# Two routed expert layers after a long convolution: the second routing replaced by running ranks, units of 512 tokens

**Trace summary.** The page is one execution under the profiler, slowest core; times in us unless marked ns, Lnnn a source line. Parts: engine busy times, 40 slices in busy tenths (PEclk is TensorE's granted clock), DMA queues, the critical chain, the costliest instruction groups (busy, mean ns, idle before and its releaser), DMA issues. The chain is left out here.

```text
span 2361.7 us, 55985 instructions
## 1 busy us (share of the span) xinstructions
PE 2230.4 (94%) x15678; PEld 2075.8 (88%) x15678; DVE 1851.1 (78%) x4187; ACT 1233.8 (52%) x2380; POOL 1638.6 (69%) x1677
## 2 busy tenths in 40 slices
PE   7999999999998984899999999995789999999998
PEld 5888888888886984799999999995789999999997
DVE  3888888888887669777777777777977777777775
ACT  2111111111110226877777777774777787878775
POOL 1999999999997123267666676764127777777775
PEclk8999999999999556999999999998899999999999
DMA  3111111111110224011111111114101111111111
GB/s 105 45 53 50 47 53 50 48 52 50 53 50 25 89 111 142 11 38 38 43 40 43 41 40 43 38 43 139 26 15 42 41 42 43 40 42 43 41 42 27
DMA packets 95450, 119.44 MB, mean 51 GB/s; under 512 B 14640, under 2 KB 81203, under 8 KB 95284
## 3 DMA queue, kind: packets, MB, share of 16 engines
q1 hardware_dynamic: 76788, 81.72, 11.5%
q0 software_dynamic: 18624, 37.30, 6.3%
HBM read 82.41 MB, written 37.46 MB: 51 GB/s over the span
## 5 line engine op out<-in xcount | busy, mean ns | idle before, releaser
L322 ACT ACTIVATE uparts<-us 128x540 fp32r<-128x540 f32 x64 | 41.9, 654 | 589.2 <-PE bank L351 463.8
L1044 POOL DMA_INDIRECT out<-orow,idx x194 | 257.2, 1326 | 101.0 <-issue 56.9
L1034 POOL DMA_INDIRECT xg_a<-token_rows,pick x194 | 200.1, 1031 | 161.9 <-issue 109.5
L1010 POOL TENSOR_TENSOR w2s_a<-w_whole,w2s_a 128x1024 fp32r<-128x1024 f32 x97 | 233.6, 2409 | 110.0 <-DVE w2s_a L1186 108.8
L1034 POOL DMA_INDIRECT xg_b<-slot_rows,pick x194 | 190.4, 981 | 147.2 <-SPq L1013 80.9
L1201 DVE SCALAR_TENSOR_TENSOR ht_a<-bank,ht_a 128x512 fp32r<-128x512 f32 x388 | 249.1, 683 | 52.6 <-ACT ht_a L1162 52.6
L1201 DVE SCALAR_TENSOR_TENSOR ht_b<-bank,ht_b 128x512 fp32r<-128x512 f32 x388 | 248.7, 683 | 0.7 <-ACT ht_b L1162 0.6
L414 DVE TENSOR_TENSOR tmp<-bank,consts 90x512 f32<-90x512 f32 (+1 forms) x320 | 197.0, 616 | 51.2 <-POOL yb L498 38.2
L1077 PE MATMUL bank<-ht_a,w2s_a 128*128 128x256 f32 x776 | 228.1, 294 | 0.0
L1077 PE MATMUL bank<-ht_b,w2s_b 128*128 128x256 f32 x776 | 227.2, 293 | 0.0
L497 POOL TENSOR_TENSOR side<-tmp 90x256 f32<-90x256 f32 (+1 forms) x320 | 212.3, 664 | 18.0 <-DVE tmp L416 13.5
(11 more groups left out here) (193 smaller groups left out, 7396.6 us busy)
## 6 DMA issues: line engine op xcount, KB each, us to landing
slot_rows<-srow SPq DMA_DIRECT2D x49, 258.0 KB, 3.1
us<-xc SPq DMA_DIRECT2D x64, 180.0 KB, 2.4
vs<-vc SPq DMA_DIRECT2D x64, 180.0 KB, 2.3
xe<-xc SPq DMA_DIRECT2D x64, 180.0 KB, 2.3
token_rows<-arow SPq DMA_DIRECT2D x18, 640.0 KB, 2.9
raw_a<-w1a SPq DMA_DIRECT2D x8, 512.0 KB, 7.4
w_whole<-w2a SPq DMA_DIRECT2D x8, 512.0 KB, 7.5
raw_b<-w1b SPq DMA_DIRECT2D x8, 512.0 KB, 7.5
```

The costliest lines, as they stand in the source:

```text
L322: nc.scalar.activation(uparts[:, r, 0].rearrange("p s n -> p (s n)"), us[:, r].rearrange("p s n -> p (s n)"), ACT.Copy).then_inc(u_hi, 1)
L1010: ops.tensor_tensor(w2s[:, r, 1, :], w2_whole[:, bass.ds(at, FF)], w2s[:, r, 0, :].bitcast(F32), ALU.subtract).then_inc(w2_staged, 1)
L1034: nc.gpsimd.indirect_dma_start(xg[:, 2 * r + c, :], None, source, bass.IndirectOffsetOnAxis(ap=pick[:, 2 * g + c:2 * g + c + 1].bitcast(U3 ...
L1044: nc.gpsimd.indirect_dma_start(target, bass.IndirectOffsetOnAxis(ap=idx2[:, 2 * r + c:2 * r + c + 1].bitcast(U32), axis=0), orow[:, 2 * r ...
```

**Old kernel.**

- time, median of 3 runs: 2364.37 us (2363.88 to 2365.56)
- profiled execution, its own time: 2363.83 us
- its span: 2361.7 us
- TensorE (PE) busy: 2230.4 us, 94%
- VectorE (DVE) busy: 1851.1 us, 78%
- ScalarE (ACT) busy: 1233.8 us, 52%
- GpSimd (POOL) busy: 1638.6 us, 69%
- TensorE's granted clock, mean: 0.95

**Reference program.**

```python
y = irfft(rfft(x * v, n=2 * S) * rfft(h_filt, n=2 * S))[:, :S]      # S = 11456, two batches
x = (x * y).reshape(22912, 128)
# first mixture
e = argmax(x @ w_gate, axis=1)                                      # 8 experts
x = softmax(x @ w_gate)[n, e] * (maximum(x @ w1[e], 0) @ w2[e])     # w1[e]: 128 x 1024, w2[e]: 1024 x 128
# second mixture, weights and gates of its own
e = argmax(x @ w_gate, axis=1)
out = softmax(x @ w_gate)[n, e] * sigmoid(x @ w_output_gate)[n, e] * (maximum(x @ w1[e], 0) @ w2[e])
```

**Change tried.** The second routing is gone. While the first mixture runs, VectorE works out each result row's next expert and its rank among that expert's rows so far (a running count per expert, with two small matmuls for each set of 512 rows), in fourteen small steps spread over the slots of the loop. GpSimd scatters the rows, unscaled and with gate and target token beside them, to that expert's region in DRAM. The second mixture reads a unit as consecutive rows of a region with one plain DMA and scatters the results to their tokens, now scaled by the gate in `keep_rows`. Before it starts, 256 padding rows are written behind each region, and the unit list is worked out from the counts.

A unit is now 512 tokens where an expert has them ("quad", 41 units) and 256 otherwise ("single", 15 units); the sum of rows stays 97 times 256. Layers 1 and 2 alternate in slots of one PSUM bank. In the first mixture GpSimd gathers, splits w2 and scatters; ScalarE stages both weights. In the second the weights are loaded whole and split unit by unit by ScalarE and VectorE; their load starts when the first mixture has staged its last weights.

```diff
--- before.py
+++ after.py
+QUADS = (-(-NTOK // 256) - E) // 2
+SINGLES = PAIRS_FILLED - 2 * QUADS
+UNITS = QUADS + SINGLES
...
-        for tag, nq, source, target, w1, w2 in (("a", QA, token_rows, slot_rows, w1a, w2a),
-                                                ("b", Q, slot_rows, out, w1b, w2b)):
-            route(nc, sem, sb, Space(nc, behind_weights), tag, nq, bank, const, sconst, member, pick, dest,
-                  expert_at, weights, w1, w2)
-            mixture(nc, sem, sb, Space(nc, behind_weights), tag, bank, weights, const, gate_s, member, pick,
-                    dest, expert_at, source, target)
+        route(nc, sem, sb, Space(nc, behind_weights), bank, const, sconst, member, pick, dest, skip, run, expert_at_a,
+              weights, w1a, w2a)
+        filled = mixture_a(nc, sem, sb, Space(nc, behind_weights), bank, weights, next_weights, w1b, w2b, const, sconst,
+                           gate_s, pick, dest, skip, expert_at_a, run, token_rows, regions)
+        mixture_b(nc, sem, sb, Space(nc, behind_weights), bank, next_weights, const, run, expert_at_b, row_at, tail_at,
+                  filled, regions, out)
...
+def mixture_a(...):
...
+            sp.wait_ge(w1_staged, 2 * UNITS)
+            sp.wait_ge(w2_staged, UNITS)
+            w1_next, w2_next = next_weights
+            for k in range(E):
+                sp.dma_start(w1_next[:, k * FF:(k + 1) * FF], w1b[k]).then_inc(next_in, 16)
+                sp.dma_start(w2_next[:, k * FF:(k + 1) * FF].rearrange("p (c d) -> p c d", d=D),
+                             w2b[k].rearrange("(c p) d -> p c d", p=P)).then_inc(next_in, 16)
...
+            def scatter(m):
+                k = m % 3
+                pool.wait_ge(placed, m + 1)
+                pool.sem_inc(issued, 1)
+                for c in range(tiles_in_set(m)):
+                    nc.gpsimd.indirect_dma_start(
+                        regions, bass.IndirectOffsetOnAxis(ap=place[:, k, c:c + 1].bitcast(U32), axis=0),
+                        srow[:, k, c, 0:W], None, bounds_check=NULL - 1, oob_is_err=False,
+                    ).then_inc(rows_out[k], 16)
+
+            def split_w2(u):
+                at = expert(pool, u)
+                pool.wait_ge(w2_hi, u + 1)
+                pool.sem_inc(issued, 1)
+                nc.gpsimd.tensor_tensor(w2s[:, u % 2, 1, :], w2_whole[:, bass.ds(at, FF)],
+                                        w2s[:, u % 2, 0, :].bitcast(F32), ALU.subtract).then_inc(w2_staged, 1)
+
+            gather(0)
+            gather(1)
+            for s, (i, g) in enumerate(SLOTS):
+                if g == 0 and i + 2 < UNITS:
+                    gather(i + 2)
+                if g == 2 and i < UNITS:
+                    split_w2(i)
+                for m in sets_at(s, 14):
+                    scatter(m)
...
+            def layer1(u, g):
...
+                wait(pe, hid_lo, groups_before(u) + g - 3)
+                per = 8 // groups_of(u)
+                n = 512 // per
+                for h in range(per):
+                    f = g * per + h
+                    mm = product(bank[:, g % 4, h * n:(h + 1) * n], [w1s[:, r, a, f * P:(f + 1) * P] for a in range(2)],
+                                 [xt[:, r, a, 0:n] for a in range(2)], True, True)
+                mm.then_inc(hid_done, 1)
...
+            for s, (i, g) in enumerate(SLOTS):
+                if i < UNITS:
+                    layer1(i, g)
+                if 1 <= i <= UNITS:
+                    per = groups_of(i - 1) // groups_of(i)
+                    for k in range(g * per, (g + 1) * per):
+                        layer2(i - 1, k)
+                if g == 0 and i + 1 < UNITS:
+                    turn(i + 1)
+                if g == 1 and 0 <= i - 2 < UNITS:
+                    turn_rows(i - 2)
+                for m in sets_at(s, 9):
+                    rank(m, min(i + 2, UNITS))
...
+def mixture_b(...):
...
+            for e in range(E):
+                at = sp.value_load(tail_at[0:1, e:e + 1], min_val=0, max_val=NULL - 256)
+                sp.dma_start(regions[bass.ds(at, 256), :].rearrange("(c p) d -> p c d", p=P),
+                             const("padding").unsqueeze(1).broadcast_to([P, 2, W])).then_inc(tails_out, 16)
...
+            for u in range(UNITS):
+                k, n = u % 4, tiles_of(u)
+                if u >= 4:
+                    sp.wait_ge(rows_out[k], done_in(k, u - 4))
+                at = sp.value_load(row_at[0:1, u:u + 1], min_val=0, max_val=NULL if n == 2 else NULL - 512)
+                sp.dma_start(xg[:, 4 * k:4 * k + n, :],
+                             regions[bass.ds(at, n * P), :].rearrange("(c p) d -> p c d", p=P)).then_inc(rows_in[k], 16)
...
+            for u in range(UNITS):
+                pool.wait_ge(rows_kept, u + 1)
+                pool.sem_inc(issued, 1)
+                for c in range(tiles_of(u)):
+                    nc.gpsimd.indirect_dma_start(
+                        out, bass.IndirectOffsetOnAxis(ap=xg[:, 4 * (u % 4) + c, 0:1].bitcast(U32), axis=0),
+                        orow[:, 4 * (u % 2) + c, :], None, bounds_check=NTOK - 1, oob_is_err=False,
+                    ).then_inc(rows_out[u % 4], 16)
```

More of the change, by code:

```diff
@@ L904, in _ @@
             link(ins)
+            per_expert = {k: e8[k][:, :].unsqueeze(1).broadcast_to([P, nq, E]) for k in ("more", "offset")}
+            link(V.scalar_tensor_tensor(mine, slots, 0.0, per_expert["more"], ALU.is_ge, ALU.mult))
+            link(V.tensor_tensor(shift, mine, per_expert["offset"], ALU.add))
+            link(V.tensor_tensor(slots, slots, shift, ALU.add))
             link(V.tensor_tensor(mine, slots, member[:, 0:nq, :], ALU.mult))
@@ L937, in _ @@
             V.tensor_copy(pick[:, :], at)
[L938 to L953, removed]
+            far, late = cols["slot_f"], cols["row_f"]
@@ new lines, in tiles_of, with first_tile, groups_of, groups_before @@
+def tiles_of(u):
+    return 4 if u < QUADS else 2
+def first_tile(u):
+    return 4 * min(u, QUADS) + 2 * max(u - QUADS, 0)
+def groups_of(i):
+    return 8 if i < QUADS else 4
+def groups_before(u):
+    return 8 * min(u, QUADS) + 4 * max(u - QUADS, 0)
+def set_of(u):
+    return u if u < QUADS else QUADS + (u - QUADS) // 2
+def place_in_set(u):
+    return 0 if u < QUADS else 2 * ((u - QUADS) % 2)
+def closer_of(m):
+    return m if m < QUADS else min(QUADS + 2 * (m - QUADS) + 1, UNITS - 1)
@@ new lines, in past_ends @@
+def past_ends(V, e8, cmp, const):
+    for lo, hi, ends in ((0, QUADS, "quad_ends"), (QUADS, UNITS, "single_ends")):
+        n = hi - lo
+        ins = V.tensor_tensor(cmp[:, lo:hi, :], const("iota_q")[:, 0:n].unsqueeze(2).broadcast_to([P, n, E]),
+                              e8[ends][:, :].unsqueeze(1).broadcast_to([P, n, E]), ALU.is_ge)
+    return ins
+UNIT_COLS = ("eight1", "pairs", "quads", "quad_ends", "quad_starts", "until", "since", "taken", "singles",
+             "single_ends", "single_starts")
@@ L954, in mixture, with mixture_a @@
+def mixture_a(nc, sem, sb, stack, bank, weights, next_weights, w1b, w2b, const, sconst, gate_s, pick, dest, skip,
+              expert_at, run, source, regions):
     w1_parts, w2_whole = weights
     names = ("turned", "x_hi", "x_kept", "w1_staged", "w2_hi", "w2_staged", "hid_done", "hid_hi", "hid_lo",
[L956 to L960, removed]
@@ L980, in mixture @@
[L980 to L998, removed]
@@ L1000, in expert @@
[L1000 to L1011, removed]
+             "hid_read", "y_kept", "rows_turned", "rows_kept", "shifted", "exped", "selected", "sig", "scanned",
@@ new lines, in mixture_a @@
+    xg = sb("xg_a", [P, 8, D], stack=stack)
+    xt = sb("xt_a", [P, 2, 2, 512], F32R, stack=stack)
+    w1s = sb("w1s_a", [P, 2, 2, FF], F32R, stack=stack)
+    w2s = sb("w2s_a", [P, 2, 2, FF], F32R, stack=stack)
+    ht = sb("ht_a", [P, 2, FC * 512], F32R, stack=stack)
+    yt = sb("yt_a", [P, 2, 512], stack=stack)
+    TURNED = D + 2 * E
+    srow = sb("srow", [P, 3, 4, 2 + TURNED], stack=stack)
+    ident_gates = sb("ident_gates", [P, TURNED], stack=stack)
+    t8 = {k: sb(f"{k}_a", [P, 2, 4, E], stack=stack) for k in ("sh", "ex", "eq2", "one", "z1", "slots", "mine")}
@@ new lines, in mixture_a, with sets_at @@
+    t4 = {k: sb(f"{k}_a", [P, 2, 4], stack=stack) for k in ("mx", "mx2", "sum", "sum2", "zsel", "exz", "den", "rank")}
+    member = sb("member_a", [P, 2, E, 4], BF16, stack=stack)
+    upto = sb("upto_a", [P, 2, E, 4], BF16, stack=stack)
+    before = sb("before_a", [P, 2, E], stack=stack)
+    place = sb("place_a", [P, 3, 4], I32, stack=stack)
+    STEPS = UNITS + 5
+    SLOTS = slots_of(STEPS)
+    CLOSED = [SLOTS.index((closer_of(m) + 2, 1)) for m in range(SETS)]
+    def sets_at(s, after):
+        return [m for m in range(SETS) if CLOSED[m] + after == s]
@@ L1028, in _, with gather @@
         @block.gpsimd
         def _(pool):
-            def gather(g, half, r):
-                wait(pool, x_kept, g - 1)
+            def gather(u):
+                r = u % 2
```

(216 more changed lines are left out.)

505 lines of the change are left out of this document (335 added, 170 removed).

**Predicted.** TensorE was taken to bound both mixtures before, with GpSimd becoming the first mixture's bound after the change. Terms of -48 us (second mixture) and -33 us (stretch before it) sum to -81 us: 2283 us, range 2235 to 2330.

**Effect.** Change in run time: +24.6%.

The changed kernel takes 2945.14 us (2939.71 to 2948.96), against 2364.12 us for the kernel before beside it: 1.2456 times as long, interval 1.2435 to 1.2478. The change made the kernel 581 us slower.

A forecast was written before the change was run, and what follows sets the result against it.

The forecast's parts named there:

- That term: Second mixture: a 512-token unit saves about 48 times 0.025 us, 1.2 us; 41 of them give -48 us.
- slower outcome: First mixture: GpSimd's scatter wait for fourteen placement steps isn't hidden; 16.5 us per 512-token unit, 107 us more, 2390 us; chance of slower 0.11.
- A matmul of 512 columns: Second mixture: 0.107 us of a 256-column matmul's 0.12 is columns, so 0.21 to 0.22 us was expected for 512.
- GpSimd's list as the bound: First mixture: four gathers, four scatters and one w2 split take about 13.9 us per 512-token unit; TensorE would need some 11.3.
- the fill: First mixture: about 10 us added to the time of 41 large and 15 small units, giving near 705 us.
- the -33 us for the stretch to the second mixture: First gather to the second mixture: 753 us before; 705 plus about 15 for padding writes, unit list and first rows, 720 after.

**Why the prediction was wrong.**

The forecast was 2283 us, 81 less than before; the changed kernel takes 2945 us, 581 more.

**The cause.** In the second mixture the load of a unit's rows waits until the scatter of the unit four places earlier has landed, since gate and target token stay in the row buffer until then. That unit is scaled in the middle of the step just before the one at whose start TensorE turns the loaded rows, so half a step, some 5.9 us (half of 11.8), has to cover scaling, four scatter issues, the scatter's landing (2.25 us), the load's issue and its landing (2.80 us): 11.1 us. TensorE then stands still for 7 us in each 512-token unit, and runs at half clock for about 5 us after it. One more buffer for a unit's rows (with the tiles moved in SBUF to make room) brings the time from 2945 to 2453 us; eight buffers bring 2453 us too; four buffers with the tiles moved alone leave it at 2948 us. So 492 of the 581 us are this ring. Of the other 89 us or so, about 51 lie ahead of the second mixture and 37 in it.

**The step that failed.** "A 512-token unit saves about 48 times 0.025 us, 1.2 us; 41 of them give -48 us." That term prices a unit of the second mixture by TensorE's matmuls alone, and puts every wait there at nothing. The new wait for a buffer's scatter stood in the diff and was not walked through from step to step; the slower outcome that the forecast did name looked for a wait in the first mixture alone, on GpSimd for VectorE's placement of the rows. Measured, the second mixture went from 616 to 1147 us.

**The size of the same term.** A matmul of 512 columns was taken at 0.21 to 0.22 us. With five row buffers and a second accumulator bank, so that neither wait is left, a unit takes 11.80 us, and 12.37 us was the pace of two units of 256 before: 0.57 us gained, not 1.2. With 48 matmuls and eight turns of 0.11 us, 11.80 us leaves 0.2275 us for a matmul of 512, and 12.37 us leaves 0.1197 us for one of 256: 13 to 14 ns above columns over 2.4 GHz in either. At half clock there is no such extra (0.43 and 0.21 us). The forecast let the extra vanish with the longer matmul. The Trainium skill, page "TensorE: Matmul & The Clock Gate", section "Wait — 56ns, not 53.3ns?", has a fixed cost per matmul that shows at the full clock alone; the traces agree in kind, but its 2.5 ns are 13 to 14 ns for these float32r products, and the measurement decides. The small units were left at their old price: in that run the 256-token units follow each other at about 7.5 us, against 6.19 before, so 15 of them give back some 20 of the 23 us that 41 large ones gain. TensorE waited there for the split of w2 (10.8 us in 14 waits); what makes the rest is not shown.

**What was not seen at all.** Running the two layers in alternate slots puts the last sums of one unit just ahead of the first of the next in one PSUM bank, where the kernel before had all of layer 1 between them. With five row buffers TensorE stood idle 0.60 us in each unit for that; a second bank made a unit 0.86 us shorter and took 32 us off the time.

**First mixture.** The forecast had GpSimd's list as the bound: four gathers, four scatters and one w2 split, 13.9 us for a 512-token unit. Measured were 14.1, but that agreement is in part luck. The list itself took 12.3 us (a scatter with its issue was priced at 1.5 us, where the 1.34 and 0.30 us it was taken from add up to 1.64, and took 1.3), and 1.75 us more went into the wait for VectorE's placement, the wait on which the forecast built its slower outcome. That wait and GpSimd's w2 split hang together: while the split ran, one small operation of the placement took 1.90 us on VectorE in place of 0.18, and TensorE waited 1.3 us for the split. With the split moved to VectorE (on top of five row buffers) GpSimd's list was 2.4 us shorter, but a unit only 0.75 us: the list was the bound by that much and no more, with TensorE close behind. Two other terms were too small. The 256-token units were priced at 8.2 us from GpSimd's list alone and took about 10.9: there GpSimd waited 3 to 5 us for the placement of a set, and TensorE up to 3.7 us for GpSimd's split; which of them started the delay is not shown. And the fill was put at about 10 us, where 17 us passed from the first gather to the first split, and 29 from the last split to the end of the last scatter. From the first gather to the last scatter the stage took 773 us, not 705, and from there to the first load of rows of the second mixture 20 us, not 15. So the -33 us for the stretch to the second mixture became +40, after 11 us more ahead of the first gather, in the first routing, which the forecast put at nothing.

**What stays.** With five buffers and two accumulator banks the kernel is still 2.3% slower than before. The two stretches of that run: the second mixture's first layer 1 begins 54 us later than before, and the second mixture takes 8 us more. Dropping the second routing did free time (121.5 us lay between the first mixture's last main matmuls, near 1624, and 1745.5; now some 46 us, from 1750 to 1796), but the first mixture's loop, from its first gather to those matmuls, grew by more than that, from about 637 to about 753 us. How much of this growth GpSimd's scatters make is not shown, as a first mixture without them was not tried; moving the w2 split from GpSimd to VectorE won 42 us back. That move and the second bank were not run together; if their gains add up, the estimate is 2380 us, still above the 2364 of before.

**What to carry to other kernels.**

Where a buffer is held from a load until a store made from it has landed, walk once round: name the step at which unit u is needed, the step at which unit u-n gives its buffer back, and put the whole trip (store issue, landing, load issue, landing) into the difference; here half a step stood against 11 us, and one more buffer was worth 492 us. A wait that four generations of buffers seem to make remote can be half a step away when the pipeline holds a unit for three and a half of them. When every engine idles in a stretch, follow the chain until the same instruction comes back, and move one operation in it: if the time moves by about that amount for each lap, it is a ring (here 2.86 us a lap where 3.5 were moved).

**What the runs showed of the hardware.**

- The two transfers of the lap took 2.25 us (the last 128-row scatter of GpSimd, 64 KB, issue to landing) and 2.80 us (a 260 KB load issued by SyncE). The Trainium skill, page "DMA: Bandwidth & Descriptors", section "Anatomy of one DMA — SWDGE (gpsimd) path", gives about 2.0 us for a DMA issued by GpSimd plus its bytes over 436 GB/s, an estimate of 2.15 us for the scatter; the trace agrees within a tenth or so.
- An indirect DMA of 128 rows held GpSimd 0.98 us plus 0.30 us issue beside VectorE operations that read one tile in PSUM, and 1.43 us when it began inside VectorE's 1.22 us split, which reads two tiles of SBUF. In the second mixture of the kernel before, scatters beside such a split took up to 1.81 us and their mean was 1.34 us, and a forecast that carries this mean over is too dear.
- A VectorE operation of 128x32 with both inputs in SBUF took 1.90 us when it met GpSimd's 2.38 us split, and ended with it (1303.43 and 1303.37 us); with the split on VectorE it took 0.18 us.
- TensorE's granted clock was 0.81 in the middle of the second mixture with a 7 us stall in each unit, and 1.00 with the 0.60 us stalls that remained with five buffers.
